# Moving work between engines and queues in a fused attention and two-MLP kernel: weights normalised on GpSimd in the first 16 steps, P·V one step later there, x loaded earlier, MLP2's first eviction ahead of MLP1's last outputs

## The chip, the cores and the metric

The kernel runs on one core of one Trainium2 chip. The metric is the device time of one execution in microseconds (us). All arithmetic is float32 on both sides of the comparison.

## The reference, cut to what matters

Four batches of eight heads, 576 positions, head size 64. Weights more than tau below the row's maximum are dropped before the softmax; the result, 2304 tokens by 512, passes two MLPs of 2048 hidden units.

```python
scores = scale * np.matmul(q, k.transpose(0, 1, 3, 2))
thresh = np.max(scores, axis=-1, keepdims=True) - tau
scores = np.where(scores >= thresh, scores, -1000000000.0)
attn = np.exp(scores - np.max(scores, axis=-1, keepdims=True))
attn = attn / (np.sum(attn, axis=-1, keepdims=True) + 1e-09)
x = np.matmul(attn, v)                      # then (B*S, H*D)
h = x @ w_in;  g = h * (1.0 / (1.0 + np.exp(-1.702 * h)));  x = g @ w_out      # MLP1
h = x @ w_in2; g = h * np.tanh(np.log1p(np.exp(h)));        y = g @ w_out2     # MLP2
```

## The kernel before, in words

Every float32 operand of a product is kept as a high part, rounded for TensorE's fast float32 format, and a low part, the remainder; a product is two or three matmuls of parts.

**Attention** runs as 144 steps, one block of 128 query rows of one head each (`STEPS`). The first 16 (`FRONT`) are the first 256 rows of the eight heads of batch 0, two steps per head; no MLP work runs beside them. Each engine has its own loop over the slots n = 0 to 146 and does its part of several steps in slot n, in the order in which the loop is written: TensorE the transpose of step n-2 (`pe_turn`), the scores of step n+1 (`pe_scores`) and, when a group of rows is complete, P·V for it (`pe_pv`); VectorE the threshold mask and row sum of step n-1 (`dve_mask`, `dve_inv`), the row maximum of step n (`dve_max`) and the low part of the transposed weights (`dve_p_lo`); ScalarE their high part (`act_p_hi`), the evictions, the high parts of k, q, v and of MLP weights (`act_w_hi`, one block every second slot), the normalisation of step n-1 (`act_norm`) and the exponential of step n (`act_exp`); GpSimd three one-column operations per step (`pool_row`) and low parts of k, v and weights. All DMAs are issued by SyncE's queue (SP), in the order of its own loop, in which a wait holds up all that follows.

**MLP1** works on nine chunks of 256 tokens. A chunk is eight "up" pieces and eight "down" pieces of 24 matmuls. 108 of the 144 pieces are spread over the slots (`PIECES_AT`, from `READY`), the last 36 follow after the steps (`ALONE`): the end of chunk 6, then chunks 7 and 8. A chunk begins with the load of its tokens from DRAM (`sp_x_load`, which waits for the stores of attention output and for the "up" pieces of the chunk before, whose buffer it takes), their high part (`act_x_hi`) and low part (`dve_x_lo`).

**MLP2** works on six chunks of 384 tokens in 24 groups of 512 hidden units. A group is an "up" of 48 matmuls (`pe_up2`), the copy out of PSUM and the clipping at 20 on VectorE (`dve_hidden`), exponential, logarithm and tanh on ScalarE, the gating (`dve_gate2`) and a "down" of 36 matmuls (`pe_down2`). TensorE's order is up 0, the last two pieces of MLP1, up 1, up 2, down 0, up 3, down 1, up 4. All ups write the same four banks of PSUM: up g waits until `dve_hidden` has copied group g-1. MLP2's weights come in 16 blocks (`W2_ORDER`), made into high and low part by ScalarE and VectorE, some beside MLP1's last pieces (`W2_WITH`), some behind the first groups (`W2_BEHIND`).

## Time and profile before

| | |
|---|---|
| three runs | 1269.24, 1275.47, 1275.65 us; median 1275.47 |
| the profiled execution | 1274.48 us, of which the profile's span is 1271.9 us |
| TensorE (PE) busy | 1137.1 us, 89% |
| VectorE (DVE) busy | 774.2 us, 61% |
| ScalarE (ACT) busy | 751.1 us, 59% |
| GpSimd (POOL) busy | 326.5 us, 26% |
| granted TensorE clock, mean | 0.953 |

Busy shares are means over stages: steps without MLP work (to about 120 us), steps with it (to 734 us), MLP1 alone (to 867 us), MLP2. Line numbers (L468) are those of the kernel before.

### The profile page before, as it was taken

To read this page: it belongs to the slowest core of one execution; us is meant where nothing else is said; L and a number is where in the kernel's file an instruction comes from. 1 tells how busy PE (TensorE), PEld (TensorE's weight loads), DVE (VectorE), ACT (ScalarE), POOL (GpSimd) and SP (SyncE) were. 2 spreads that over 40 slices of the span, in tenths; PEclk is the share of its full clock that TensorE was granted. 3 is DMA by queue.
4 is the path that set the end of the run, shared out by engine and by line. 5 is a ranking of instruction groups with operands and counts; after the bars stand their busy time and mean duration, and the time that the engine had idled before them with its cause. 6 is when DMAs were issued, how large, how long until landed. Compare 5 with 4: busy or idle time off the path is not lost.

```text
span 1271.9 us, 19607 instructions
## 1 busy us (share of the span) xinstructions
PE 1137.1 (89%) x7472; PEld 1074.6 (84%) x7472; DVE 774.2 (61%) x1396; ACT 751.1 (59%) x1024; POOL 326.5 (26%) x646
## 2 busy tenths in 40 slices
PE   4677898999998988999998979797999999999998
PEld 3566897998898987898998979797898998989897
DVE  4666877678887876688777724265544444434443
ACT  5767776676776766677666612154754545555553
POOL 4555554344434443344443300000000000000000
PEclk9867998899999998999999989899999999999999
DMA  7622213223123222223222010251000010100000
GB/s 223 194 69 69 63 44 97 65 74 92 57 60 111 75 56 80 64 78 99 62 81 74 19 36 1 95 196 51 25 25 25 1 50 1 33 19 25 25 26 25
DMA packets 95117, 81.48 MB, mean 64 GB/s; under 512 B 47664, under 2 KB 80432, under 8 KB 95024
## 3 DMA queue, kind: packets, MB, share of 16 engines
q1 hardware_dynamic: 95024, 80.24, 21.5%
q8 instruction: 59, 0.97, 0.3%
q14 instruction: 34, 0.28, 0.1%
HBM read 66.06 MB, written 14.16 MB: 63 GB/s over the span
## 4 chain that ended last, share of the span: by engine, by line
PE 60%; DVE 16%; ACT 10%; DMA 7%; issue 5%; POOL 0%; SPq 0%; ACTq 0%; DVEq 0%
PE ps_s L660 15%; PE ps_r L555 11%; PE ps_r L683 8%; PE ps_r L576 6%; DMA k_ll_raw<-in_k 5%; PE ps_t L683 4%; PE ps_t L440 4%; PE ps_r L453 4%; PE ps_s L431 4%; PE ps_t L576 3%; DVE e_buf L493 3%; ACT e_buf L468 2%; DVE neg_max L485 2%; DVE pt_lo L506 2%; ACT e_buf L461 2%
## 5 line engine op out<-in xcount | busy, mean ns | idle before, releaser
L440 PE MATMUL ps_t<-ident,e_buf 128*128 128x128 f32 x720 | 117.2, 299 | 66.7 <-DVE pt_lo L506 41.3
L493 DVE SCALAR_TENSOR_TENSOR e_buf<-ps_s,thr,e_buf 128x576 f32<-128x576 f32 x144 | 117.2, 814 | 82.3 <-ACT e_buf L461 80.7
L555 PE MATMUL ps_r<-x_hi,wi_lo 128*128 128x256 f32 x544 | 161.6, 297 | 1.2 <-DVE g_lo_raw L594 0.7
L440 PEld LDWEIGHTS ps_t<-ident,e_buf 128*128 128x128 f32 x720 | 91.0, 154 | 78.6 <-ACT e_buf L468 51.4
L555 PE MATMUL ps_r<-x_lo,wi_hi 128*128 128x256 f32 x544 | 156.5, 288 | 0.0
L555 PE MATMUL ps_r<-x_hi,wi_hi 128*128 128x256 f32 x544 | 156.2, 287 | 0.0
L523 POOL TENSOR_SCALAR thr<-neg_max,tau_sb 128x1 f32<-128x1 f32 x144 | 61.2, 425 | 358.9 <-DVE neg_max L485 358.7
L506 DVE TENSOR_TENSOR pt_lo<-ps_t,pt_hi 128x640 fp32r<-128x640 f32 x144 | 118.2, 821 | 51.0 <-ACT pt_hi L473 49.3
L473 ACT CAST pt_hi<-ps_t 128x640 fp32r<-128x640 f32 x144 | 100.0, 694 | 76.1 <-PE ps_t L440 73.3
L727 DVE COPY hidden<-ps_s 128x768 f32<-128x768 f32 x48 | 45.7, 957 | 161.5 <-PE ps_s L660 161.5
L756 ACT ACTIVATE m_lo_raw<-m_lo_raw 128x1536 f32<-128x1536 f32 x24 | 35.8, 1493 | 177.5 <-DVE m_lo_raw L734 177.5
L576 PE MATMUL ps_r<-g_hi,wo_lo 128*128 128x256 f32 x464 | 137.1, 296 | 3.0 <-DVE y_acc L618 1.4
L660 PE MATMUL ps_s<-x_hi,wi_lo 128*128 128x384 f32 x384 | 129.8, 338 | 9.5 <-DVE hidden L727 7.1
L576 PE MATMUL ps_r<-g_hi,wo_hi 128*128 128x256 f32 x464 | 132.9, 286 | 0.0
L576 PE MATMUL ps_r<-g_lo,wo_hi 128*128 128x256 f32 x464 | 132.8, 286 | 0.0
L660 PE MATMUL ps_s<-x_lo,wi_hi 128*128 128x384 f32 x384 | 129.1, 336 | 0.0
L660 PE MATMUL ps_s<-x_hi,wi_hi 128*128 128x384 f32 x384 | 129.1, 336 | 0.0
L468 ACT ACTIVATE e_buf<-e_buf,even_share,inv_sum 128x576 f32<-128x576 f32 x144 | 124.9, 867 | 3.1 <-DVE inv_sum L501 3.0
L431 PE MATMUL ps_s<-k_ll,q_st 128*128 128x288 f32 x320 | 101.5, 332 | 18.6 <-DVE e_buf L493 10.8
L453 PE MATMUL ps_r<-pt_lo,v_st 128*128 128x256 f32 (+1 forms) x320 | 99.3, 328 | 15.4 <-DVE pt_lo L506 15.4
L461 ACT ACTIVATE e_buf<-ps_s,neg_max 128x576 f32<-128x576 f32 x144 | 105.3, 731 | 7.1 <-DVE neg_max L485 6.9
L555 PEld LDWEIGHTS ps_r<-x_hi,wi_lo 128*128 128x128 f32 x544 | 107.1, 197 | 2.8 <-DVE g_lo_raw L594 1.8
(94 smaller groups left out, 3135.9 us busy)
## 6 DMA issues: line engine op xcount, KB each, us to landing
k_ll_raw<-in_k SPq DMA_DIRECT2D x64, 288.0 KB, 2.8
v_st_raw<-in_v SPq DMA_DIRECT2D x64, 160.0 KB, 3.0
wi_lo_raw<-in_moe_w_in SPq DMA_DIRECT2D x16, 512.0 KB, 5.0
wo_lo_raw<-in_moe_w_out SPq DMA_DIRECT2D x16, 512.0 KB, 5.4
q_raw<-in_q SPq DMA_DIRECT2D x32, 192.0 KB, 3.0
x_lo_raw<-x_scratch SPq DMA_DIRECT2D x9, 512.0 KB, 4.3
x_scratch<-y_acc SPq DMA_DIRECT2D x9, 512.0 KB, 3.5
x_lo_raw<-x_scratch SPq DMA_DIRECT2D x6, 768.0 KB, 4.6
```

The costliest lines, as they stand in the source:

```text
L431: mm = pe.matmul(ps_s[:, 2 * (n % 2) + half, 0:HS], q_st[u % 2][:, q_cols(hd, i)], kk[u % 2][:, cols], start=t == 0, stop=t == len(todo) - 1)
L440: mm = pe.transpose(t_flat[:, j * P:(j + 1) * P], e_buf[n % 3][:, j * P:(j + 1) * P], ident[:, :])
L453: mm = pe.matmul(bank[:, 0:w], v_st[u % 2][:, j, :], pt[:, j, :], start=j == 0 and part == 0, stop=j == NJ - 1 and part == 1)
L461: act.activation(halves(e_buf[n % 3][:, 0:S]), scores(n), ACT.Exp, bias=neg_max[:, n % 4:n % 4 + 1], scale=1.0).then_inc(s["exped"], 1)
L468: act.activation(e, e, ACT.Identity, bias=even_share[:, n % 4:n % 4 + 1], scale=inv_sum[:, n % 4:n % 4 + 1]).then_inc(s["normed"], 1)
L473: act.copy(pt_of(n)[0], turned_tile(n)).then_inc(s["p_hi"], 1)
L493: dve.scalar_tensor_tensor(out=e, in0=scores(n), scalar=thr[:, c], in1=e, op0=ALU.is_ge, op1=ALU.mult, accum_out=row_sum[:, c]).then_inc(s ...
L506: dve.tensor_tensor(lo, turned_tile(n), hi.bitcast(F32), ALU.subtract).then_inc(s["p_lo"], 1)
L555: mm = pe.matmul(bank[:, part * CH:(part + 1) * CH], wi[w][:, k, f * P:(f + 1) * P], x[:, k, :], start=t == 0, stop=t == 3 * KT - 1)
L576: mm = pe.matmul(bank[:, part * CH:(part + 1) * CH], wo[w][:, f, d * P:(d + 1) * P], g[:, at_:at_ + CH], start=t == 0, stop=t == 11)
L660: mm = pe.matmul(ps_s[:, u, 0:CH2], wi[w][:, k, f * P:(f + 1) * P], x[:, k, :], start=t == 0, stop=t == 3 * KT - 1)
L683: mm = pe.matmul(down2_banks[tt], g_[:, fl, tt * P:(tt + 1) * P], wo[w][:, f, :], start=j == 0 and fl == 0 and step == 0, stop=j == NG - 1 ...
```

## The change

**Normalisation.** In steps 0 to 15 `pool_norm` does on GpSimd what `act_norm` did, ahead of `pool_row`, with a semaphore of its own that `pe_turn` waits on.

**P·V.** In slots 0 to 17 TensorE does the scores of step n+1 ahead of P·V, and ScalarE, VectorE and SP evict and store its result a slot later.

**Slots.** `READY` is one later, so that pieces are spread from slot 23 on, not 22; chunks 0, 1, 3 and 5 start a slot later. x is loaded four slots ahead of its chunk, not three.

**MLP1 alone.** The x load of chunks 7 and 8 is issued when the last "up" of the chunk before is done, ahead of the y store, and its parts are made one piece earlier.

**MLP2's start.** `dve_hidden(0)` comes ahead of the evictions of MLP1's last two pieces; four weight blocks move from beside those pieces to behind group 0, and the last two from behind group 1 to behind group 2.

```diff
-READY = [GROUPS[g][4] + 7 for g in CHUNK_GROUP]
+READY = [GROUPS[g][4] + 8 for g in CHUNK_GROUP]
...
         def pe_turn(pe, n):
-            pe.wait_ge(s["normed"], n + 1)
+            if n < FRONT:
+                pe.wait_ge(s["normed_first"], n + 1)
+            else:
+                pe.wait_ge(s["normed"], n - FRONT + 1)
...
+        def pool_norm(pool, n):
+            e = e_buf[n % 3][:, 0:S]
+            pool.wait_ge(s["inverted"], n + 1)
+            pool.wait_ge(s["share_ready"], n + 1)
+            pool.tensor_scalar(e, e, inv_sum[:, n % 4:n % 4 + 1], even_share[:, n % 4:n % 4 + 1], ALU.mult,
+                               ALU.add).then_inc(s["normed_first"], 1)
...
-                   enumerate(((0, 0), (0, 1), (1, 2), (2, 4), (4, 6), (6, 8), (8, 10), (10, 12)))}
-        W2_BEHIND = {0: W2_ORDER[12:14], 1: W2_ORDER[14:16]}
+                   enumerate(((0, 0), (0, 1), (1, 2), (2, 4), (4, 6), (6, 8)))}
+        W2_BEHIND = {0: W2_ORDER[8:12], 1: W2_ORDER[12:14], 2: W2_ORDER[14:16]}
...
+                if n < FRONT + 2:
+                    if n >= 2:
+                        pe_turn(pe, n - 2)
+                    pe_scores(pe, n + 1)
+                    if n - 3 in GROUP_AT:
+                        pe_pv(pe, GROUP_AT[n - 3])
+                    continue
...
-                if 0 <= n - 1 < N:
+                if FRONT <= n - 1 < N:
                     act_norm(act, n - 1)
...
-                if k in CHUNK_START:
-                    dve_x_lo(dve, CHUNK_START[k])
+                if k == len(PIECES) - 2:
+                    dve_hidden(dve, 0)
...
-                    if START_SLOT[c] is not None and START_SLOT[c] - 3 == n:
+                    if START_SLOT[c] is not None and START_SLOT[c] - 4 == n:
                         sp_x_load(sp, c, stores)
+            sp_x_load(sp, PIECES[ALONE[0]][1] // QUARTERS + 1, stores)
             for k in ALONE:
-                if k in CHUNK_START:
-                    sp_x_load(sp, CHUNK_START[k], stores)
+                if PIECES[k][0] == "up" and PIECES[k][1] % PAIRS == PAIRS - 1 and chunk_of(PIECES[k]) < CHUNKS - 1:
+                    sp_x_load(sp, chunk_of(PIECES[k]) + 1, stores)
```

Where the instructions stand, at three places. **ScalarE and GpSimd in two steps of the front.** The numbers behind names tell buffers apart; `pt_hi` is the high part of the transposed weights, `e_buf` the exponentials, `pv_half_sb` the evicted half of P·V. ScalarE before:

```order
L473 CAST pt_hi<-ps_t 128x5x128
L481 COPY pv_half_sb<-ps_r 64x256
L403 CAST v_st_67<-v_st_raw 128x5x64
L355 CAST wi_hi<-wi_lo_raw 128x4x256
L468 ACTIVATE e_buf_73<-e_buf_73,even_share,inv_sum 128x576
L461 ACTIVATE e_buf_71<-ps_s,neg_max 128x576
L473 CAST pt_hi<-ps_t 128x5x128
L377 CAST k_hh_62<-k_ll_raw 128x576
L391 ACTIVATE q_st_60<-q_raw_58 128x256
L468 ACTIVATE e_buf_71<-e_buf_71,even_share,inv_sum 128x576
L461 ACTIVATE e_buf_72<-ps_s,neg_max 128x576
```

ScalarE of the change, the same two steps:

```order
L476 CAST pt_hi<-ps_t 128x5x128
L403 CAST v_st_67<-v_st_raw 128x5x64
L355 CAST wi_hi<-wi_lo_raw 128x4x256
L464 ACTIVATE e_buf_71<-ps_s,neg_max 128x576
L476 CAST pt_hi<-ps_t 128x5x128
L484 COPY pv_half_sb<-ps_r 64x256
L377 CAST k_hh_62<-k_ll_raw 128x576
L391 ACTIVATE q_st_60<-q_raw_58 128x256
L464 ACTIVATE e_buf_72<-ps_s,neg_max 128x576
```

GpSimd of the change in two steps of the front; before, the rows of L539 are not there:

```order
L539 TENSOR_SCALAR e_buf_71<-e_buf_71,inv_sum,even_share 128x576
L526 TENSOR_SCALAR thr<-neg_max,tau_sb 128x1
L529 TENSOR_SCALAR none_in<-thr,neg_max 128x1
L532 TENSOR_SCALAR even_share<-none_in 128x1
L408 TENSOR_TENSOR v_st_69<-v_st_raw,v_st_69 128x5x64
L366 TENSOR_TENSOR wi_lo<-wi_lo_raw,wi_hi 128x2x256
L539 TENSOR_SCALAR e_buf_72<-e_buf_72,inv_sum,even_share 128x576
```

The two normalisations (L468) have left ScalarE for GpSimd, where they stand ahead of the threshold of the next step, and the P·V eviction has moved from the step with v and the weight block to the step with k and q.

**SP's queue from the last attention stores to the weights of MLP2.** `x_pair` is attention output, `y_acc` the output of a chunk of MLP1. Before:

```order
L1016 DMA x_scratch<-x_pair 64x320
L639 DMA x_scratch<-y_acc 512x1x256
L635 DMA x_lo_raw<-x_scratch 128x4x256
L639 DMA x_scratch<-y_acc 512x1x256
L635 DMA x_lo_raw<-x_scratch 128x4x256
L351 DMA wi_lo_raw<-in_moe_w_in 128x4x256 x4
```

The change:

```order
L1051 DMA x_scratch<-x_pair 64x320
L645 DMA x_lo_raw<-x_scratch 128x4x256
L649 DMA x_scratch<-y_acc 512x1x256
L645 DMA x_lo_raw<-x_scratch 128x4x256
L649 DMA x_scratch<-y_acc 512x1x256
L351 DMA wi_lo_raw<-in_moe_w_in 128x4x256 x4
```

Each of the two loads of x (chunks 7 and 8) has moved ahead of the store of the chunk that is being finished.

**VectorE where MLP1 ends and MLP2 begins.** `wi_lo` and `wo_lo` are low parts of MLP2's weight blocks, `hidden` the copy out of PSUM. Before:

```order
L703 TENSOR_TENSOR wo_lo<-wo_lo_raw,wo_hi 128x1024 x2
L618 SCALAR_TENSOR_TENSOR y_acc<-ps_r,y_acc 128x512
L703 TENSOR_TENSOR wi_lo<-wi_lo_raw,wi_hi 128x4x256 x2
L618 SCALAR_TENSOR_TENSOR y_acc<-ps_r,y_acc 128x512
L703 TENSOR_TENSOR wo_lo<-wo_lo_raw,wo_hi 128x1024 x2
L727 COPY hidden_88<-ps_s 128x768 x2
L734 TENSOR_SCALAR m_lo_raw<-hidden_88 128x1536
L703 TENSOR_TENSOR wo_lo<-wo_lo_raw,wo_hi 128x1024 x2
L727 COPY hidden_89<-ps_s 128x768 x2
```

The change:

```order
L713 TENSOR_TENSOR wo_lo<-wo_lo_raw,wo_hi 128x1024 x2
L737 COPY hidden_88<-ps_s 128x768 x2
L744 TENSOR_SCALAR m_lo_raw<-hidden_88 128x1536
L628 SCALAR_TENSOR_TENSOR y_acc<-ps_r,y_acc 128x512 x2
L713 TENSOR_TENSOR wi_lo<-wi_lo_raw,wi_hi 128x4x256 x2
L713 TENSOR_TENSOR wo_lo<-wo_lo_raw,wo_hi 128x1024 x2
L737 COPY hidden_89<-ps_s 128x768 x2
```

The first group's copy and clipping have moved ahead of MLP1's last two evictions and of four weight blocks; those four now stand in a row between group 0 and group 1.

## Rows read from the trace of the kernel before

**Rows 1.** Waits of TensorE: waiting line, awaited line, total us, times, longest

```profile
PE ps_t L440 <- DVE pt_lo L506: 41.3, 29, 4.2
PE ps_t L440 <- ACT e_buf L468: 25.3, 15, 3.1
PE ps_t L555 <- DVE x_lo L627: 17.0, 2, 8.5
```

**Rows 2.** Busy us: PE, PEld, DVE, ACT, POOL (count); granted clock, DMA share, GB/s

```profile
30.00:60.00 30.00, 19.99 (x89) 17.07 (x88) 19.74 (x45) 21.19 (x34) 17.69 (x31) 0.89 0.69 216
```

**Rows 3.** Chain of waits in the front: start, us, what

```profile
15.95 1.34 PE ps_s L431 x4
...
60.16 0.84 DVE e_buf L493 x2
...
62.91 1.30 PE ps_t L440 x5
64.21 2.15 PE ps_r L453 x10
```

**Rows 4.** Timeline of ScalarE in the front: start, us, instruction

```profile
31.13 0.69 ACT L473 CAST pt_hi<-ps_t 128x640 fp32r<-128x640 f32 x1 [0.65 <-PE ps_t L440]
...
32.61 0.86 ACT L468 ACTIVATE e_buf<-e_buf,even_share,inv_sum 128x576 f32<-128x576 f32 x1
33.37 0.73 ACT L461 ACTIVATE e_buf<-ps_s,neg_max 128x576 f32<-128x576 f32 x1
...
81.61 0.73 ACT L461 ACTIVATE e_buf<-ps_s,neg_max 128x576 f32<-128x576 f32 x1
```

**Rows 5.** Timeline of GpSimd

```profile
0.71 0.20 POOL L955 MEMSET ident<- 128x128 f32 x1 [0.29 <-POOLq L1074]
...
53.23 1.55 POOL L383 TENSOR_TENSOR k_ll<-k_ll_raw,k_hh 128x288 fp32r<-128x288 f32 x2
...
58.67 1.27 POOL L366 TENSOR_TENSOR wi_lo<-wi_lo_raw,wi_hi 128x512 fp32r<-128x512 f32 x1
```

**Rows 6.** Timeline of ScalarE where chunk 4 of MLP1 is prepared

```profile
482.46 1.04 ACT L623 CAST x_hi<-x_lo_raw 128x1024 fp32r<-128x1024 f32 x1 [5.41 <-DMA x_lo_raw<-x_scratch]
```

**Rows 7.** Chain of waits at the start of chunk 8

```profile
804.08 4.65 DMA x_lo_raw<-x_scratch
...
808.75 1.05 ACT x_hi L623
...
811.11 7.45 PE ps_t L555 x48
818.56 5.76 PE ps_r L555 x48
```

**Rows 8.** Timeline of TensorE at the start of chunk 7

```profile
753.57 0.58 PE L555 MATMUL ps_t<-x_hi,wi_lo 128*128 128x256 f32 x1 [8.53 <-DVE x_lo L627]
```

**Rows 9.** Timeline of VectorE, attention's last eviction

```profile
734.02 0.48 DVE L516 TENSOR_TENSOR x_pair<-ps_r,pv_half_sb 64x320 f32<-64x320 f32 x1 [0.61 <-ACT pv_half_sb L481]
```

**Rows 10.** Timeline of TensorE, first matmuls of MLP2's ups 1 and 2

```profile
871.20 0.41 PE L660 MATMUL ps_s<-x_hi,wi_lo 128*128 128x384 f32 x1 [4.01 <-DVE hidden L727]
...
884.39 0.41 PE L660 MATMUL ps_s<-x_hi,wi_lo 128*128 128x384 f32 x1 [3.06 <-DVE hidden L727]
```

**Rows 11.** Timeline of ScalarE at MLP2's start

```profile
872.94 1.49 ACT L756 ACTIVATE m_lo_raw<-m_lo_raw 128x1536 f32<-128x1536 f32 x1 [14.60 <-DVE m_lo_raw L734]
...
879.94 1.98 ACT L698 CAST wo_hi<-wo_lo_raw 128x1024 fp32r<-128x1024 f32 x2
```

**Rows 12.** Timeline of VectorE at MLP2's start

```profile
881.01 2.36 DVE L703 TENSOR_TENSOR wo_lo<-wo_lo_raw,wo_hi 128x1024 fp32r<-128x1024 f32 x2 [8.10 <-ACT wo_hi L698]
...
895.85 2.36 DVE L703 TENSOR_TENSOR wo_lo<-wo_lo_raw,wo_hi 128x1024 fp32r<-128x1024 f32 x2 [4.78 <-ACT wo_hi L698]
```

**Rows 13.** Chain of waits in MLP2's first chunk

```profile
909.53 0.97 DVE hidden L727
...
918.18 8.59 PE ps_s L660 x48
```

More of the change, by code:

```diff
@@ L226, in thresholded_attention_two_mlps @@
                  "q_hi k_hi v_hi q_lo k_lo v_lo w_hi w_lo w_lo_too w2_lo "
-                 "qk_done maxed thr_ready flagged share_ready exped masked eps_ready inverted normed turned "
+                 "qk_done maxed thr_ready flagged share_ready exped masked eps_ready inverted normed_first normed turned "
                  "p_hi p_lo pv_done pv_half pv_sum "
@@ L793, in thresholded_attention_two_mlps, with chunk_before @@
         W2_WITH = {downs_alone[n]: W2_ORDER[a:b] for n, (a, b) in
-                   enumerate(((0, 0), (0, 1), (1, 2), (2, 4), (4, 6), (6, 8), (8, 10), (10, 12)))}
-        W2_BEHIND = {0: W2_ORDER[12:14], 1: W2_ORDER[14:16]}
+                   enumerate(((0, 0), (0, 1), (1, 2), (2, 4), (4, 6), (6, 8)))}
+        W2_BEHIND = {0: W2_ORDER[8:12], 1: W2_ORDER[12:14], 2: W2_ORDER[14:16]}
+        def chunk_before(k):
+            kind, n = PIECES[k][:2]
+            c = n // QUARTERS + 1
+            return c if kind == "down" and n % QUARTERS == 3 and PIECES[k][2] == 0 and c < CHUNKS else None
         @block.tensor
@@ L803, in _ @@
             for n in range(N + 3):
-                turn_first = n < FRONT + 2
-                if turn_first and 0 <= n - 2 < N:
-                    pe_turn(pe, n - 2)
+                if n < FRONT + 2:
[5 more added lines that the diff above has]
+                    continue
                 if n - 3 in GROUP_AT:
                     pe_pv(pe, GROUP_AT[n - 3])
-                if not turn_first and 0 <= n - 2 < N:
+                if n - 2 < N:
                     pe_turn(pe, n - 2)
@@ L846, in _ @@
                     act_g_hi(act, pair)
+                if n < FRONT + 2 and n - 4 in GROUP_AT:
+                    act_pv(act, GROUP_AT[n - 4])
                 for u in K_PREP.get(n, []):
@@ L850, in _ @@
                     act_q_hi(act, u)
-                if n - 3 in GROUP_AT:
+                if n >= FRONT + 2 and n - 3 in GROUP_AT:
                     act_pv(act, GROUP_AT[n - 3])
@@ L869, in _ @@
                 kind = PIECES[k][0]
-                if k in CHUNK_START:
-                    act_x_hi(act, CHUNK_START[k])
                 if kind == "up":
@@ L880, in _ @@
                     last = []
+                    c = chunk_before(k)
+                    if c is not None:
+                        act_x_hi(act, c)
                     if PIECES[k][1] == QUARTERS * CHUNKS - 2 and PIECES[k][2] == 0:
@@ L913, in _ @@
                     dve_p_lo(dve, n - 2)
-                if n - 3 in GROUP_AT:
+                if n < FRONT + 2 and n - 4 in GROUP_AT:
+                    dve_pv(dve, GROUP_AT[n - 4])
+                if n >= FRONT + 2 and n - 3 in GROUP_AT:
                     dve_pv(dve, GROUP_AT[n - 3])
@@ L935, in _ @@
                     dve_y(dve, *PIECES[k][1:])
+                    c = chunk_before(k)
+                    if c is not None:
+                        dve_x_lo(dve, c)
                     if PIECES[k][1] == QUARTERS * CHUNKS - 2 and PIECES[k][2] == 0:
@@ L942, in _ @@
                     dve_rows(dve, g // NG - 1)
-                dve_hidden(dve, g)
                 if g >= 1:
+                    dve_hidden(dve, g)
                     dve_gate2(dve, g - 1)
@@ L960, in _ @@
             for n in range(-1, N):
+                if 0 <= n - 1 < FRONT:
+                    pool_norm(pool, n - 1)
                 if n >= 0:
@@ L987, in sp_v, with groups_summed @@
             sp.dma_start(v_raw[u % 2][:, :, D:P], vt[b, h]).then_inc(v_in[u % 2], 16)
+        def groups_summed(n):
+            return [GROUP_AT[m] for m in ([n - 4] if n < FRONT + 2 else [n - 3]) if m in GROUP_AT]
         @block.sync
@@ L1012, in _ @@
                         sp_v(sp, u + 2)
+                for g in groups_summed(n):
                     sp.wait_ge(s["pv_sum"], g + 1)
@@ L1021, in _ @@
                 for c in range(CHUNKS):
-                    if START_SLOT[c] is not None and START_SLOT[c] - 3 == n:
+                    if START_SLOT[c] is not None and START_SLOT[c] - 4 == n:
                         sp_x_load(sp, c, stores)
+            sp_x_load(sp, PIECES[ALONE[0]][1] // QUARTERS + 1, stores)
             for k in ALONE:
-                if k in CHUNK_START:
-                    sp_x_load(sp, CHUNK_START[k], stores)
+                if PIECES[k][0] == "up" and PIECES[k][1] % PAIRS == PAIRS - 1 and chunk_of(PIECES[k]) < CHUNKS - 1:
+                    sp_x_load(sp, chunk_of(PIECES[k]) + 1, stores)
                 if PIECES[k][0] == "down" and PIECES[k][1] % QUARTERS == 3 and PIECES[k][2] == 1:
```

## The prediction

> **What bounds the kernel now.** I read the waits of TensorE over the whole span first, since it is the busiest engine, and then its stages. [rows 1] name three waits that this change touches: 41.3 us for the low part of the transposed weights, 25.3 us for the normalised weights, and 17.0 us, in two waits only, for the low part of x. The last are the starts of chunks 7 and 8.
>
> The first 16 steps are bound by no engine: in 30 us of them ScalarE is busy 21.2 us, TensorE 20.0, VectorE 19.7, GpSimd 17.7, at a granted clock of 0.89 [rows 2]. What sets the pace is a loop through all of them. From step 5 to step 15 the exponential comes from 33.37 to 81.61 us [rows 4], 9.65 us for two steps. I followed the chain of waits for one such pair: the mask on VectorE, a transpose on TensorE, P·V (2.15 us), then ScalarE's evictions, its weight block, the normalisation and the exponential [rows 3, 4]. After the steps TensorE is dense except at three places: chunks 7 and 8 and the first two groups of MLP2 [rows 7, 8, 10].
>
> **The front, steps 0 to 16.** The change takes two normalisations per pair of steps from ScalarE, 0.76 us each by the distance of two starts in [rows 4], and puts scores ahead of P·V. The loop that is left, for two steps: scores of an odd step 1.34, P·V 2.15, transpose 1.30 [rows 3]; on ScalarE high part, k and q 1.48 (31.13 to 32.61, [rows 4]) and the P·V eviction, which I take at 0.3; exponential 0.73 [rows 4]; mask 0.84 [rows 3]; hand-overs 0.1. That is 8.2 us. P·V is still in this loop, since the next transpose stands behind it. A granted clock at its upper level would shorten the matmuls' part, so 8.2 is not a floor of its own.
>
> GpSimd gets the two normalisations. Its own load is 17.69 us in 30, that is 5.7 per pair of 9.65 us [rows 2], and I add 0.5 for the gaps between its instructions, which depend on one another: 6.2. It has never run this operation here. From below I bound one by ScalarE's 0.76 [rows 4]. From above by GpSimd's own two-tensor subtraction: 288 columns take 0.78 (half of 1.55) and 512 take 1.27 [rows 5], 2.2 ns a column, so 576 columns take 1.41. In between, a fill of 128 columns takes 0.20 [rows 5], in proportion 0.90. The normalisation reads one tensor, so it is nearer to the last: 0.90, and 0.1 of gap. GpSimd then needs 6.2 + 2.0 = 8.2 us per pair, the same as the loop. With 0.76 it is 7.9, with 1.41 it is 9.2.
>
> The Trainium skill's page "GPSIMD Engine Reference", section 8 (Key points), speaks against this move: for elementwise work VectorE is structurally about twice as fast as GpSimd. Its section 4.1 (Engine selection) softens that for operations with one input, which it calls roughly line-rate. By the first rule a normalisation would take about 1.5 us, and the sum would be some 5 us worse than mine; by the second it would be mine. No run here shows the operation on GpSimd yet.
>
> I take 8.3 us per pair, since two loops of equal length disturb one another. Five pairs save 5 × 1.35 = 6.8. Up to step 5 the normalisations of steps 0, 2 and 4 leave the path (2.3) and part of the first P·V (about 0.7), 3.0 in all. The front gives **10 us**, between 4 (9.2 per pair: 2.2 + 3.0, less a little) and 13 (7.9, and a start that gains more). What is late next is GpSimd: behind its normalisation stand the threshold of the next step, which the mask waits for, and low parts of k and weights. VectorE and SP get the P·V result a slot later; the buffers of two groups alternate, so nobody waits for it.
>
> **The slots, 17 to 146.** Slot 22 loses its piece and the 108 pieces fall closer. TensorE's work is the same; one light slot comes in, one goes out. I charge 1 us, between -1 and +8: this stage is made of many near-ties. The earlier load pays where ScalarE sat 5.41 us in front of the high part of x [rows 6]. There the load had been queued directly behind a store whose landing it waits for. But k for the next steps was queued behind the same load and must still come, so I count 3 of the 5.4. In chunk 6 the load moves to such a place behind a store, but its use is two slots away; k stands behind it, for which I charge nothing, up to 3. Sum for the stage: **-2 us**, from -6 to +8.
>
> **Chunks 7 and 8.** In chunk 8 the load starts after the last eviction of chunk 7; it takes 4.65 us, the parts of x 2.36 (808.75 to 811.11), and TensorE starts after that [rows 7]. Now the load is issued when the last "up" of chunk 7 is done, with four "down" pieces of 5.76 / 2 = 2.88 us [rows 7] still to do on TensorE, 11.5 us. Load and parts need 7.0, so all is ready. In chunk 7 attention's stores must land first: the last eviction ends at 734.50 [rows 9], TensorE runs out at 753.57 - 8.53 = 745.04 [rows 8]. Of these 10.5 us load and parts take 7.0, so the store has 3.5 to be issued and to land; the store is a sixth of the load in size, so I cost this wait at nothing, 2 us at most. TensorE's clock is also low after such a gap: 48 matmuls take 7.45 us in place of 5.76 [rows 7], 1.7 us, and I take 2 for the other. Sum 17.0 + 1.7 + 2 = **21 us**, from 17 to 22.
>
> **MLP2's start.** Up 0 ends two pieces (5.76 us) before TensorE runs out at 871.20 - 4.01 = 867.19 [rows 10], so at 861.4. Its copy no longer waits behind VectorE's weight blocks: copy 0.97 [rows 13] and clipping, about 1, end at 863.5. Up 1 follows at once, 4.0 us earlier, and without its low clock: it took 871.20 to 881.33 (884.39 - 3.06), 10.1 us, where 8.59 is usual [rows 10, 13]; it ends at 875.8. ScalarE needs 7.0 us from the exponential to the first weight block [rows 11], so its blocks begin at 870.5, VectorE's part 1.07 behind (879.94 to 881.01), and now there are four at 1.18 [rows 11, 12]: until 876.3. Then come the copy of group 1 and, 1.1 us later (883.3 to 884.39), up 2 at about 877.4 instead of 884.39: 7 us gained.
>
> That is not kept. The last two blocks now stand behind group 1's gating in front of group 3's copy. One round from blocks to blocks takes 895.85 - 881.01 = 14.84 us [rows 12]; group 1's copy at 876.3 gives group 2's at 891.1 and group 3's at 906.0, some 3 us after up 3 is done. Its second half, at 906.8, is what was at 909.53 before; 8.65 us later x of the second chunk is ready and up 4 starts [rows 13]: at 915.5 instead of 918.18. From up 2 to up 4 TensorE took 33.8 us (884.39 to 918.18), so it has run out at 877.4 + 33.8 = 911.2 and stands 4.3 us. Behind a gap of 4.01 us the 48 matmuls took 1.5 us more than usual, as worked out above; I take 0.7 of it. So **2 us** remain, from 1 to 3.
>
> The Trainium skill's page "TensorE: Matmul & The Clock Gate", Part 1, says that the array's default is the throttled clock and that activity releases it. By that rule the new gap costs the 1.5 us, and the trace agrees after 4.01 us.
>
> **Sum.** 10 + 2 + 21 + 2 = 35 us. The profiled execution took 1274.5 us (span 1271.9 and 2.6 around it) and is 1.0 below the median of the runs, so 1239.5 by the profile and 1240 to 1241 by the median. I predict 1240.
>
> **Rivals.**
> - GpSimd becomes the bound of the front: the normalisation takes 1.4 us or more, a pair 9.2, the front saves 4 to 5. For it: its only wide operations here go at 2.2 ns a column. Against: they read two tensors. Time 1246. It decides from about 1.1 us per normalisation. Chance 0.2.
> - The slots after step 17 fall worse: where pieces of two or three meet in a slot and the k load comes late, each of seven chunks loses 1 to 2 us, 10 in all. For it: ScalarE stood 5.41 us at one such place [rows 6]. Against: the same work, one slot on. Time 1250. Chance 0.12.
> - The four blocks in a row don't delay group 3, because ScalarE catches up: up 4 keeps the 7 us; or TensorE's clock stays up in the front. Time 1231 to 1235. Chance 0.08.
> - The loads of chunks 7 and 8 are not early after all, since SP stands at another wait: 10 us less for one of them, 1250. The order shows nothing ahead of them but stores. Chance 0.05.
> - Slower than before: the normalisation is very slow on GpSimd. The other parts give 25 us; to be 6 slower the eight pairs must lose 31, a pair take 13.5, one normalisation 3.6 us, four times the fill's rate. Time 1281 and up. Chance 0.02.
> - The forecast, 1235 to 1245: 0.53.
>
> **How the numbers follow.** 1240 is the likeliest case. The bounds of the terms give 1274.5 - (13 + 6 + 22 + 3) = 1230 and 1274.5 - (4 - 8 + 17 + 1) = 1260; both ends together are unlikely. From 1229 to 1251 I hold the forecast, the first three rivals and part of the fourth, some 8 in 10. Three runs before span 6.4 us, 0.5%, about what this kernel's measurement can tell from no change. Faster by more than that (below 1269): 0.96; within: 0.02; slower: 0.02.
>
> **What the profile of the changed kernel would show.** TensorE's wait for the low part of x: from 17.0 us to below 2. The exponentials of steps 5 and 15 about 41.5 us apart, not 48.2; GpSimd's normalisation near 0.9 us. No wait of 5 us before the high part of x in chunk 4. MLP2: up 1 directly behind MLP1's last piece, a gap of 1 to 2 us before up 2 and a new one of 4 to 5 before up 4. I am wrong if the first 90 us shrink by less than 5 us, if slots 17 to 146 take longer than 1 us more than before, or if the new gap isn't there.

## The result and the profile after

The changed kernel takes 1234.66 us (median of 4 runs, 1232.36 to 1236.55), the kernel before 1272.43 in the same series (4 runs, 1269.24 to 1275.65). The ratio is 0.970 (0.966 to 0.974). The profiled execution took 1233.13 us, its span is 1231.2, 40.7 us less than the 1271.9 of before; the mean granted clock is 0.968.

I cut both spans at the starts of the same pieces of work, read from the timelines: exponentials of steps 5, 15, 17 and 143, and the first matmul of MLP2's ups 0 and 5.

| stretch | before | after | difference | predicted |
|---|---|---|---|---|
| start to step 17 | 90.69 | 78.30 | -12.4 | -10 |
| of it step 5 to step 15 | 48.24 | 39.66 | -8.6 | -6.8 |
| step 17 to step 143 | 632.17 | 625.68 | -6.5 | -2 |
| step 143 to up 0 (chunks 7, 8) | 130.10 | 108.42 | -21.7 | -21 |
| up 0 to up 5 (MLP2's start) | 81.85 | 81.68 | -0.2 | -2 |

The differences add up to 40.8 us, all of the gain. The page after, first part (busy us, share of the span, instructions):

```profile
PE 1120.8 (91%) x7472; PEld 1060.3 (86%) x7472; DVE 778.0 (63%) x1396; ACT 738.2 (60%) x1008; POOL 338.8 (28%) x662
```

Waits of TensorE after, over the whole span (waiting line, awaited line, total us, times, longest):

```profile
PE ps_t L443 <- DVE pt_lo L509: 41.0, 32, 4.3
PE ps_s L431 <- DVE e_buf L496: 16.8, 19, 3.2
PE ps_t L443 <- ACT e_buf L471: 8.0, 4, 5.2
PE ps_s L670 <- DVE x_lo L726: 6.7, 5, 4.8
PE ps_t L443 <- POOL e_buf L539: 4.6, 3, 1.8
PE ps_s L670 <- DVE hidden L737: 1.6, 1, 1.6
```

Against [rows 1]: the low part of the weights is waited for as before. The normalised weights cost 8.0 us from ScalarE and 4.6 from GpSimd, where 25.3 stood. The two waits for the low part of MLP1's x are gone from the list.

**The front.** Window 30 to 60 us (PE, PEld, DVE, ACT, POOL; clock, DMA share, GB/s), which answers to [rows 2]:

```profile
30.00:60.00 30.00, 20.31 (x106) 17.64 (x106) 25.79 (x56) 21.35 (x36) 27.34 (x46) 0.80 0.67 213
```

More is done in the window (106 matmuls, not 89), and GpSimd is now busy 27.34 of 30 us. The granted clock in this window differs between executions (0.59 in run 4, which has the old front, 0.89 in run 12, which has the new one) and doesn't follow the pace: steps 5 to 15 take 48.4 us in run 4 at 0.59 and 48.2 in the profile before at 0.89. First the instructions of the normalisation's line (shortest/median/longest ns, then the first and last start), then a piece of the chain of waits in the front, both of after:

```profile
L539 POOL TENSOR_SCALAR e_buf<-e_buf,inv_sum,even_share x16: 810/819/1186, 11.7 to 74.2; 128x576 f32<-128x576 f32 x16
```

```profile
46.01 0.82 POOL e_buf L539
...
46.92 0.28 POOL thr L526
...
47.28 1.11 POOL none_in L529
...
49.40 0.82 POOL k_ll L383
50.23 1.02 POOL e_buf L539
...
53.08 1.28 POOL wi_lo L366
54.36 0.80 POOL e_buf L539
```

Half of the normalisations take 0.82 us or less; 14.1 us for all 16 is a mean of 0.88. From 46 to 75 us the chain runs from one to the next through the one-column operations and low parts that stand behind it on GpSimd.

**MLP1's chunk 8 and MLP2's start.** Chain of waits after, against [rows 7, 13]:

```profile
760.72 5.76 PE ps_t L586 x48
766.48 5.76 PE ps_r L586 x48
772.24 5.76 PE ps_t L565 x48
...
812.56 8.34 PE ps_s L670 x48
...
872.88 1.76 DVE x_lo L726
...
874.68 11.35 PE ps_s L670 x48
```

Chunk 8's first "up" (L565) takes over from the last "down" (L586) at 772.24 without a pause and at full pace. The first matmul of up 4 on TensorE's timeline, and the window of these 48 matmuls:

```profile
874.68 0.69 PE L670 MATMUL ps_s<-x_hi,wi_lo 128*128 128x384 f32 x1 [4.77 <-DVE x_lo L726]
```

```profile
874.60:886.00 11.40, 11.32 (x49) 11.32 (x50) 0.99 (x2) 3.50 (x3) 0.00 (x0) 0.73 0.00 0
```

The new gap is there, 4.77 us (a gap of 0.49 stood at this place before), and up 4 then takes 11.35 us where 8.59 is usual, at a mean granted clock of 0.73. In finer windows of the same stretch:

```profile
874.00:876.00 2.00, 1.32 (x4) 1.32 (x5) 0.63 (x1) 1.98 (x2) 0.00 (x0) 0.50 0.00 0
876.00:878.00 2.00, 2.00 (x8) 2.00 (x7) 0.00 (x0) 1.99 (x2) 0.00 (x0) 0.50 0.00 0
...
882.00:884.00 2.00, 2.00 (x14) 2.00 (x13) 0.87 (x1) 0.00 (x0) 0.00 (x0) 1.00 0.00 0
```

TensorE, idle before, begins at the granted clock 0.50, that is 1.2 GHz, with 8 matmuls in 2 us, and ends at 1.00, that is 2.4 GHz, with 14.

### The profile page after: what moved, and what is told of

Its sections match the earlier page's. It is cut to its first block, busy times and chain, and to the rows that moved or that the text cites. A ratio compares the mean times of both kernels' runs of the same rounds, so it can differ in the third digit from the quotient of the medians.

```text
span 1231.2 us, 19607 instructions
## 1 busy us (share of the span) xinstructions
PE 1120.8 (91%) x7472; PEld 1060.3 (86%) x7472; DVE 778.0 (63%) x1396; ACT 738.2 (60%) x1008; POOL 338.8 (28%) x662
## 4 chain that ended last, share of the span: by engine, by line
PE 59%; DVE 15%; ACT 11%; DMA 7%; issue 5%; POOL 2%; SPq 0%; ACTq 0%; DVEq 0%
PE ps_s L670 15%; PE ps_r L565 12%; PE ps_r L693 8%; PE ps_r L586 7%; DMA k_ll_raw<-in_k 6%; PE ps_t L693 4%; PE ps_s L431 4%; PE ps_t L443 3%; PE ps_t L586 3%; PE ps_r L456 3%; DVE e_buf L496 3%; DVE pt_lo L509 2%; ACT e_buf L471 2%; ACT e_buf L464 2%; ACT pt_hi L476 2%
## 5 line engine op out<-in xcount | busy, mean ns | idle before, releaser
L565 PE MATMUL ps_r<-x_hi,wi_lo 128*128 128x256 f32 x544 | 160.9, 296 | 1.6 <-DVE g_lo_raw L604 1.1
L443 PE MATMUL ps_t<-ident,e_buf 128*128 128x128 f32 x720 | 112.6, 291 | 53.8 <-DVE pt_lo L509 41.0
L565 PE MATMUL ps_r<-x_lo,wi_hi 128*128 128x256 f32 x544 | 155.9, 287 | 0.0
L565 PE MATMUL ps_r<-x_hi,wi_hi 128*128 128x256 f32 x544 | 155.8, 286 | 0.0
L586 PE MATMUL ps_r<-g_hi,wo_lo 128*128 128x256 f32 x464 | 137.1, 295 | 7.9 <-DVE g_lo L615 3.8
L443 PEld LDWEIGHTS ps_t<-ident,e_buf 128*128 128x128 f32 x720 | 88.4, 150 | 63.0 <-ACT e_buf L471 28.3
L586 PE MATMUL ps_r<-g_lo,wo_hi 128*128 128x256 f32 x464 | 132.5, 285 | 0.0
L586 PE MATMUL ps_r<-g_hi,wo_hi 128*128 128x256 f32 x464 | 132.5, 285 | 0.0
L471 ACT ACTIVATE e_buf<-e_buf,even_share,inv_sum 128x576 f32<-128x576 f32 x128 | 111.0, 867 | 4.7 <-DVE inv_sum L504 4.4
L565 PEld LDWEIGHTS ps_r<-x_hi,wi_lo 128*128 128x128 f32 x544 | 106.4, 196 | 3.7 <-DVE g_lo_raw L604 1.7
L488 DVE TENSOR_REDUCE neg_max<-ps_s 128x1 f32<-128x576 f32 x144 | 107.3, 745 | 1.5 <-PE ps_s L431 1.5
```

The lines of the kernel that those rows point to most:

```text
L443: mm = pe.transpose(t_flat[:, j * P:(j + 1) * P], e_buf[n % 3][:, j * P:(j + 1) * P], ident[:, :])
L471: act.activation(e, e, ACT.Identity, bias=even_share[:, n % 4:n % 4 + 1], scale=inv_sum[:, n % 4:n % 4 + 1]).then_inc(s["normed"], 1)
L488: dve.tensor_reduce(neg_max[:, n % 4:n % 4 + 1], scores(n), AX.XY, ALU.max, negate=True).then_inc(s["maxed"], 1)
L565: mm = pe.matmul(bank[:, part * CH:(part + 1) * CH], wi[w][:, k, f * P:(f + 1) * P], x[:, k, :], start=t == 0, stop=t == 3 * KT - 1)
L586: mm = pe.matmul(bank[:, part * CH:(part + 1) * CH], wo[w][:, f, d * P:(d + 1) * P], g[:, at_:at_ + CH], start=t == 0, stop=t == 11)
```

## The experiments

Each ratio is to the kernel before on the same chip. "Step 17" is the start of its exponential, "the slots" step 17 to 143. A stretch is read from one profiled execution of the run. The whole times scatter by several us between executions, so small effects are read from the stretches. Diffs are cut to the lines that matter.

**1. Normalisation back on ScalarE, the rest as changed.**

```diff
-            if n < FRONT:
-                pe.wait_ge(s["normed_first"], n + 1)
-            else:
-                pe.wait_ge(s["normed"], n - FRONT + 1)
+            pe.wait_ge(s["normed"], n + 1)
...
-                if FRONT <= n - 1 < N:
+                if 0 <= n - 1 < N:
                     act_norm(act, n - 1)
...
-                if 0 <= n - 1 < FRONT:
-                    pool_norm(pool, n - 1)
```

> The changed kernel with the 16 normalisations back on ScalarE, all else as changed. Theory A (each part of the front change carries some of it): ScalarE's 0.76 us is back in the loop of two steps, once behind q of the odd step, so a pair takes 8.7 to 8.9 us instead of 7.9, the exponentials of steps 5 and 15 are 44 us apart instead of 39.7, and the kernel takes 5 to 6 us more than the changed one, about 1240. Theory B (only the order of P*V matters, ScalarE had slack): steps 5 to 15 stay at 40 us and the kernel at 1235.

Measured: 1239.41 us, ratio 0.971 (0.968 to 0.974). Steps 5 to 15 take 44.5 us, step 17 is at 84.8, 6.5 later than in the changed kernel; the slots take 623.6. Eight executions with the front as changed (the profile after, runs 3, 5 to 8, 11 and 12) have step 17 between 77.8 and 79.2, so the move itself is worth 5.6 to 6.9 us in the front. The ratio, 0.971 against 0.970, doesn't show it: the slots of this execution are 2.1 us shorter.

**2. P·V ahead of the scores again, evicted in the slot of before; normalisation on GpSimd.**

```diff
-                    pe_scores(pe, n + 1)
                     if n - 3 in GROUP_AT:
                         pe_pv(pe, GROUP_AT[n - 3])
+                    pe_scores(pe, n + 1)
...
-                if n < FRONT + 2 and n - 4 in GROUP_AT:
-                    act_pv(act, GROUP_AT[n - 4])
...
-                if n >= FRONT + 2 and n - 3 in GROUP_AT:
+                if n - 3 in GROUP_AT:
                     act_pv(act, GROUP_AT[n - 3])
...
-                if n < FRONT + 2 and n - 4 in GROUP_AT:
-                    dve_pv(dve, GROUP_AT[n - 4])
-                if n >= FRONT + 2 and n - 3 in GROUP_AT:
+                if n - 3 in GROUP_AT:
                     dve_pv(dve, GROUP_AT[n - 3])
```

> The changed kernel with P*V ahead of the scores again in the first 18 slots, its eviction and store in the slot of before, and the normalisation still on GpSimd. Theory A: the chain through mask, maximum, low part, transpose, P*V and weight block is back but without a normalisation, so a pair takes 8.7 us and steps 5 to 15 44 us; the kernel takes 4 to 6 us more than the changed one. Theory B: the front is back at 9.6 us a pair, 48 us, and the kernel takes 9 us more.

Measured: 1235.49 us, ratio 0.970 (0.966 to 0.973). Steps 5 to 15 take 43.0 us, step 17 is at 80.7, 2.4 later. Against step 17 at 90.69 before, the normalisation alone gives 10.0 us, the new place of P·V alone 5.9 (from run 1), both 12.4: they overlap. That they do because both shorten one loop is my reading. The stretch came out near theory A's 44 us. The whole time did not: theory A expected 4 to 6 us more than the changed kernel, and 2.4 are there at step 17, none in the ratio.

**3. MLP2's start as before: `dve_hidden(0)` behind MLP1's last evictions, the weight blocks beside the last pieces.**

```diff
-                   enumerate(((0, 0), (0, 1), (1, 2), (2, 4), (4, 6), (6, 8)))}
-        W2_BEHIND = {0: W2_ORDER[8:12], 1: W2_ORDER[12:14], 2: W2_ORDER[14:16]}
+                   enumerate(((0, 0), (0, 1), (1, 2), (2, 4), (4, 6), (6, 8), (8, 10), (10, 12)))}
+        W2_BEHIND = {0: W2_ORDER[12:14], 1: W2_ORDER[14:16]}
...
-                if k == len(PIECES) - 2:
-                    dve_hidden(dve, 0)
...
+                dve_hidden(dve, g)
                 if g >= 1:
-                    dve_hidden(dve, g)
```

> The changed kernel with MLP2's start as it was: group 0's copy behind MLP1's last evictions, weight blocks where they stood. Theory A (what is gained before up 2 is given back before up 4 by the wait for x and by the clock behind it): no difference, within 1 us of the changed kernel; from up 0 to the end of up 4 73.7 us either way. Theory B (the part is worth the 3 us by which up 4 starts earlier): 3 us more than the changed kernel.

Measured: 1234.12 us, ratio 0.967 (0.964 to 0.970), no different from the changed kernel. Up 0 to up 5 takes 81.84 us. Waits of TensorE in this run from up 0 to up 5:

```profile
PE ps_s L670 <- DVE hidden L737: 5.9, 2, 4.0
PE ps_s L670 <- DVE x_lo L726: 0.5, 1, 0.5
```

The two old gaps are back and the new one is gone: this part of the change swaps them.

**4. The kernel before, with the early loads of chunks 7 and 8 alone.**

```diff
+            sp_x_load(sp, PIECES[ALONE[0]][1] // QUARTERS + 1, stores)
             for k in ALONE:
-                if k in CHUNK_START:
-                    sp_x_load(sp, CHUNK_START[k], stores)
+                if PIECES[k][0] == "up" and PIECES[k][1] % PAIRS == PAIRS - 1 and chunk_of(PIECES[k]) < CHUNKS - 1:
+                    sp_x_load(sp, chunk_of(PIECES[k]) + 1, stores)
...
-                if k in CHUNK_START:
-                    act_x_hi(act, CHUNK_START[k])
...
+                    c = chunk_before(k)
+                    if c is not None:
+                        act_x_hi(act, c)
```

> The kernel before with one part of the change: x of chunks 7 and 8 loaded when the last up piece of the chunk before is done, its parts made one piece earlier. Theory A (the two waits of 8.5 us and the low clock behind them all go): 21.7 us less than before, about 1251, with no wait of TensorE for the low part of x. Theory B (chunk 7 still waits for attention's last stores): 11 to 15 us less.

Measured: 1248.33 us, ratio 0.979 (0.976 to 0.983). Step 143 to up 0 takes 108.42 us, as in the changed kernel, so these two loads give 21.7 us on their own. The median is 26.3 us below before; 4.3 of the difference between the two profiles lie ahead of step 143 (step 17 is 1.1 earlier, the slots 3.3 shorter), where the two programs are the same, and count as scatter.

**5 and 6. The last two weight blocks behind group 4 instead of group 2; in run 6 also three blocks behind group 0 and three behind group 1.**

```diff
-        W2_BEHIND = {0: W2_ORDER[8:12], 1: W2_ORDER[12:14], 2: W2_ORDER[14:16]}
+        W2_BEHIND = {0: W2_ORDER[8:12], 1: W2_ORDER[12:14], 4: W2_ORDER[14:16]}   # run 5
+        W2_BEHIND = {0: W2_ORDER[8:11], 1: W2_ORDER[11:14], 4: W2_ORDER[14:16]}   # run 6
```

> The changed kernel with the last two weight blocks of MLP2 behind group 4 instead of group 2. Theory A (they hold up group 3's copy, and with it x of the second chunk, TensorE for 4.8 us and its clock for 2.8 more): the gap before up 4 falls below 1 us, up 4's 48 matmuls take 8.6 us instead of 11.35, and from up 0 to up 5 it takes 75.5 us instead of 81.7; the kernel takes 6 us less. Theory B (the blocks hold up another copy wherever they stand): the gap moves to up 5 or up 6 and the time stays.

> As the kernel with the last two blocks behind group 4, and three blocks each behind groups 0 and 1 instead of four and two. Theory A: the wait before up 2 (1.6 us) loses a block, 1.2 us, and nothing comes in its place, 7 us less than the changed kernel in all, up 0 to up 5 74.5 us. Theory B: the third block behind group 1 delays group 2's copy and up 3 waits 1 us: same as without it.

Measured: 1226.79 us, ratio 0.963 (0.959 to 0.967), and 1227.15 us, 0.963 (0.960 to 0.967). Up 0 to up 5 takes 74.7 and 73.5 us, where the changed kernel took 81.7. Chain of waits at up 4, run 5:

```profile
872.14 1.76 DVE x_lo L726
...
873.94 8.59 PE ps_s L670 x48
```

Waits of TensorE at MLP2's start, run 6:

```profile
PE ps_s L670 <- DVE x_lo L726: 1.0, 2, 0.5
PE ps_s L670 <- DVE hidden L737: 0.5, 1, 0.5
```

Without the gap, up 4 takes 8.59 us again. The blocks behind group 2 caused the gap. Executions with these blocks as changed take 80.2 to 81.7 us for the stretch, so gap and low clock together cost 5.6 to 7.1 us; run 6, which also shortens the gap before up 2 from 1.65 to 0.51 us, is 6.7 to 8.2 below them. Between the two versions the stretch differs by 1.2 us, the times don't. The rest of the span behind up 5 is 337.1 us in every run, so the gap didn't move on to a later group.

**7. `READY` one earlier again (the pieces' slots as before), the load still four slots ahead.**

```diff
-READY = [GROUPS[g][4] + 8 for g in CHUNK_GROUP]
+READY = [GROUPS[g][4] + 7 for g in CHUNK_GROUP]
```

> The changed kernel with READY as before, so that pieces are spread from slot 22 on, x still loaded four slots ahead. Between the exponentials of steps 17 and 143 the kernel before took 632 and 629 us in two executions, kernels with the changed slots 624, 626, 627 and 628. Theory A (the earlier load of x made the difference): 624 to 628. Theory B (the later slots made it): 629 to 632.

Measured: 1236.90 us, ratio 0.972 (0.967 to 0.977); the slots take 626.7 us. Beside the early load the shift does nothing that can be seen: nine executions with the slots as changed take 623.6 to 629.6 us.

**8. The load three slots ahead again, `READY` as changed.**

```diff
-                    if START_SLOT[c] is not None and START_SLOT[c] - 4 == n:
+                    if START_SLOT[c] is not None and START_SLOT[c] - 3 == n:
```

> The changed kernel with x loaded three slots ahead of its chunk as before. Theory A (the gain at chunk 4 and the loss at chunk 6 are both the place of the load in SP's queue): steps 93 to 95 take 14.4 to 15.2 us again instead of 11.3 to 12.2, steps 129 to 131 13.0 instead of 14.7. Theory B (the slots' shift made them): 11.3 and 14.7 stay.

Measured: 1249.44 us (2 runs), ratio 0.978 (0.976 to 0.981), 18 us slower than the changed kernel on the same chip (run 12), which neither theory had. The slots take 640.9 us; the loss against run 12 comes in four pieces, at steps 41, 77, 94 and 113, of 4 to 6 us each, of which step 94's is partly made up again behind it. These are chunks 1, 3, 4 and 5. Against the slots of before (632.2 and 628.9 us in two executions), which have the same lead but not the shift, it is 9 to 12 us. The two places that the theories were about, steps 93 to 95 with 13.9 us and 129 to 131 with 13.5, come out near theory A and outside its figures. Wait of ScalarE before the high part of x over the whole span, and SP's queue and ScalarE at the first of these places:

```profile
ACT x_hi L633 <- DMA x_lo_raw<-x_scratch: 27.3, 7, 6.1
```

```profile
192.22 0.33 SPq L1004 DMA_DIRECT2D k_ll_raw<-in_k  x1
...
193.24 0.64 SPq L1051 DMA_DIRECT2D x_scratch<-x_pair  x1
197.74 0.56 SPq L645 DMA_DIRECT2D x_lo_raw<-x_scratch  x1
```

```profile
202.02 1.04 ACT L633 CAST x_hi<-x_lo_raw 128x1024 fp32r<-128x1024 f32 x1 [5.88 <-DMA x_lo_raw<-x_scratch]
```

The load stands directly behind a store of attention output that was queued behind loads of k and v, and SP waits 4.5 us until it has landed. The load itself takes another 4.26 us. At the other three places SP waits 2.6 to 2.7 us for the store (two stores at chunk 4), twice with k and v just as close ahead, so what is queued ahead doesn't explain the 4.5 by itself; ScalarE waits 4.0, 4.9 and 4.0 us for x there. In run 12 the same load is issued earlier, at

```profile
186.72 0.56 SPq L645 DMA_DIRECT2D x_lo_raw<-x_scratch  x1
```

2.1 us behind the store of the group before, and lands 5 us ahead of the high part of x. The wait for x is 8.2 us in 2 places there, those of chunks 7 and 8, as in the profile after.

Runs 7, 8 and 12 and the kernel before make a table of slots (us):

| | load three slots ahead | load four slots ahead |
|---|---|---|
| `READY` as before | 632.2, 628.9 | 626.7 |
| `READY` one later | 640.9 | 623.6 to 629.6 |

The shift alone costs 9 to 12 us, and with both the cost is gone. The earlier load alone gives 2 to 6 us, which the scatter of the stretch could make up; at chunk 4's own place (steps 93 to 95) it gives 2.3 to 3.1 (12.15 us in run 7, 15.2 and 14.4 with the slots and the load of before).

**9. Even steps of the front normalised on GpSimd, odd ones on ScalarE.**

```diff
-            if n < FRONT:
-                pe.wait_ge(s["normed_first"], n + 1)
+            if n < FRONT and n % 2 == 0:
+                pe.wait_ge(s["normed_first"], n // 2 + 1)
+            elif n < FRONT:
+                pe.wait_ge(s["normed"], n // 2 + 1)
...
-                if FRONT <= n - 1 < N:
+                if FRONT <= n - 1 < N or 0 <= n - 1 < FRONT and (n - 1) % 2 == 1:
                     act_norm(act, n - 1)
...
-                if 0 <= n - 1 < FRONT:
+                if 0 <= n - 1 < FRONT and (n - 1) % 2 == 0:
                     pool_norm(pool, n - 1)
```

> The changed kernel with the odd steps of the front normalised on ScalarE and the even ones on GpSimd. Theory A (GpSimd, busy 27.3 us in 30, sets the pace of 7.93 us a pair): its load falls by 0.9 a pair, steps 5 to 15 take 36 to 38 us instead of 39.7. Theory B (the loop through scores, P*V, transpose and ScalarE is as long, 7.9 to 8.2): 39 to 42 us. If ScalarE's slack is what made the move pay, 44 us.

Measured: 1234.33 us, ratio 0.970 (0.966 to 0.974); steps 5 to 15 take 38.7 us. The eight executions with the front as changed take 38.8 to 41.3 there, 39.6 in the mean, so this doesn't decide between the theories. Its window:

```profile
30.00:60.00 30.00, 19.49 (x108) 16.78 (x108) 25.07 (x57) 23.23 (x39) 24.96 (x42) 0.83 0.66 209
```

GpSimd is relieved (24.96 us, not 27.34), and the pace gains 0.8 us in ten steps against that mean. The chain of waits of this run, one pair of steps:

```profile
40.76 1.33 PE ps_s L431 x4
42.08 2.13 PE ps_r L458 x10
44.22 1.07 PE ps_t L445 x5
...
47.33 0.75 ACT e_buf L466
48.10 0.84 DVE e_buf L498 x2
...
48.98 1.33 PE ps_s L431 x4
```

Here it has left GpSimd and goes through scores, P·V, transpose, ScalarE's eviction with k and q, exponential and mask, from scores to scores in 8.22 us. That is the other loop. In this run the chain keeps off GpSimd from 34 to 57 and from 63 to 75 us and is on it in between; in the profile after, GpSimd holds it without a break from 46 to 75. So GpSimd isn't the only bound.

**10. GpSimd made longer: behind each normalisation of the front a fill of 576 columns of a buffer that is not in use then. It adds work and leaves none out.**

```diff
                 if 0 <= n - 1 < FRONT:
                     pool_norm(pool, n - 1)
+                    pool.memset(y_acc[:, 0:3, 0:192], 0.0)
```

> The changed kernel with one operation more on GpSimd behind each of the 16 normalisations, a fill of 576 columns of a buffer that is not yet in use. Theory A (GpSimd sets the pace of the front): the fill's whole time, 0.6 to 0.9 us twice a pair, is added to the 7.9 us, steps 5 to 15 take 46 to 49 us. Theory B (another loop of about the same length sets it and GpSimd has 1 us of slack a pair): 40 to 44 us.

Measured: 1239.36 us (2 runs), ratio 0.971 (0.968 to 0.973), 7.8 us above the changed kernel on the same chip (run 12); steps 5 to 15 take 43.7 us.

```profile
43.22 0.57 POOL L991 MEMSET y_acc<- 128x576 f32 x1
...
47.66 0.59 POOL L991 MEMSET y_acc<- 128x576 f32 x1
```

Two fills with their gaps add 1.3 us to a pair of steps. The mean pair takes 8.74 us, where the eight executions without the fill have 7.8 to 8.3, 7.9 in the mean: 0.5 to 1.0 of the 1.3 us come through, 0.8 against the mean. So GpSimd had some slack, about 0.5 us per pair by the means, and what goes beyond it lengthens the front. The pairs of this one profile range from 7.2 to 10.6 us, so the slack is known roughly.

**11. The best: run 6 with the load of chunk 6 three slots ahead.**

```diff
-        W2_BEHIND = {0: W2_ORDER[8:12], 1: W2_ORDER[12:14], 2: W2_ORDER[14:16]}
+        W2_BEHIND = {0: W2_ORDER[8:11], 1: W2_ORDER[11:14], 4: W2_ORDER[14:16]}
...
-                    if START_SLOT[c] is not None and START_SLOT[c] - 4 == n:
+                    if START_SLOT[c] is not None and START_SLOT[c] - (3 if c == 6 else 4) == n:
```

> The kernel with three weight blocks each behind groups 0 and 1 and two behind group 4, and for chunk 6 alone x loaded three slots ahead again, behind k instead of ahead of it. Theory A (in chunk 6 the earlier load sits behind a store that has just been issued, and k behind it): steps 129 to 131 take 13.0 us instead of 14.7, the kernel 1 to 2 us less than with the blocks alone, about 1225. Theory B (the later k load is not what delays step 131): 14.7 us, no difference.

Measured: 1228.10 us, ratio 0.961 (0.959 to 0.964), the lowest ratio of all, though not clear of those of runs 5 and 6, and 3.5 us below the changed kernel on the same chip. Chunk 6's place (steps 129 to 131) takes 13.2 us instead of 14.5 to 15.1 as in every run with the load four ahead. Against runs 5 and 6 that 1.5 us can't be seen in the time. Up 0 to up 5 takes 73.5 us, 6.9 less than in run 12; the slots, in one profile each, take 3.1 more, which leaves about half of it in the times.

**12. The changed kernel again.**

> The changed kernel once more, on the chip of the others of this call. Both theories: 0.970 of before; steps 5 to 15 between 39 and 41 us, up 0 to up 5 81.7 us, steps 93 to 95 near 12.2 or 11.3 us, steps 129 to 131 near 14.7 us.

Measured: 1231.57 us, ratio 0.965 (0.963 to 0.967). Step 17 at 79.0, the slots 624.4, up 0 to up 5 80.4. With the profile after it gives two executions of one program: the slots differ by 1.3 us, up 0 to up 5 by 1.3 (the whole of it in up 4). Over all nine executions with the changed slots these took from 623.6 to 629.6 us, mean 626.9; the slots of before 632.2, and 628.9 in run 4.

## Why the prediction was right, point by point

**The front: mechanism right, size 2 us short, one price right by luck.** The term was 10 us (4 to 13), measured 12.4 between the two profiles, and 11.6 between the mean of the two executions with the old front and that of the eight with the new. In these means 2.2 us were gained up to step 5 (forecast 3.0), 8.7 from step 5 to step 15 (6.8), and 0.7 from step 15 to step 17, a pair that I had left out when I multiplied by five. The term that was mis-sized is the pair: taken at 8.3 us, because two loops of equal length would disturb one another, it takes 7.9, less than the 8.2 worked out for either loop.

The normalisation had been taken at 0.90 us and takes 0.88 in the mean, but the way there was wrong. I had scaled a fill of 128 columns in proportion to 576; run 10 shows that a fill of 576 columns takes 0.57 to 0.59 us, not 0.90. That the normalisation costs half as much again as the fill isn't in the working. GpSimd is busy 27.34 us in 30, 7.2 per pair, where the forecast had 7.5 and 0.7 of gaps. The rule on one-input operations in the Trainium skill's "GPSIMD Engine Reference", section 4.1 (Engine selection), agrees with these rows. The twofold time by its section 8 (Key points) isn't tested, since no run has this operation on VectorE; the 1.5 us that I drew from it did not come.

Two loops of nearly equal length, as forecast, are there: lengthening GpSimd's passes through in part (run 10), and relieving it hands most of the chain to the other, at 8.22 us for one round (run 9; forecast 8.2). The rival "GpSimd becomes the bound" had put a normalisation at 1.4 us and fell by that price, not by its mechanism.

**The slots: right in net.** The term was 2 us, the one pair of profiles shows 6.5. The means of two executions with the slots of before and nine with the changed ones differ by 3.7 (630.5 to 626.9), so some 3 of the 6.5 are scatter between executions. The 3 us at chunk 4 came: steps 93 to 95 take 12.2 us, not 15.2. Chunk 6, charged at nothing and up to 3, lost 1.7 (steps 129 to 131: 13.05 to 14.76), by the load of x that now stands ahead of k:

```profile
634.60 1.12 SPq L1051 DMA_DIRECT2D x_scratch<-x_pair  x2
...
638.52 0.56 SPq L645 DMA_DIRECT2D x_lo_raw<-x_scratch  x1
639.13 0.62 SPq L1004 DMA_DIRECT2D k_ll_raw<-in_k  x1
```

```profile
643.46 0.67 ACT L377 CAST k_hh<-k_ll_raw 128x576 fp32r<-128x576 f32 x1 [4.99 <-DMA k_ll_raw<-in_k]
```

These are SP's queue and ScalarE's timeline of after. Before, k stood ahead of x and landed 2.83 us after its issue, not 4.31, and ScalarE waited 3.25 us there:

```profile
658.43 0.33 SPq L974 DMA_DIRECT2D k_ll_raw<-in_k  x1
658.94 0.56 SPq L635 DMA_DIRECT2D x_lo_raw<-x_scratch  x1
```

Run 11 puts k first again and has 13.2 us. What failed is a step that I had not made: the slots' shift and the earlier load were costed apart, 1 us and 3 us. The load alone does give its 2.3 to 3.1 us at chunk 4 (run 7), but the shift alone costs 9 to 12 (run 8 against the slots of before), and it costs nothing beside the load. I had followed the queue at two chunks only; with the shift and the old lead three more loads, those of chunks 1, 3 and 5, come to stand behind a store, beside chunk 4's, which stood there before.

**Chunks 7 and 8: right.** 21 us (17 to 22), measured 21.7, and 21.7 from run 4 alone. In chunk 7 the store's landing is hidden, as costed.

```profile
721.84 1.05 ACT L633 CAST x_hi<-x_lo_raw 128x1024 fp32r<-128x1024 f32 x1 [6.09 <-DMA x_lo_raw<-x_scratch]
```

ScalarE waits 6.09 us for the load here, and TensorE, with "down" pieces left, doesn't wait at all (from 712 to 812 us its list of waits is empty).

**MLP2's start: mechanism right, the clock's term mis-sized.** The 2 us were made of 7 gained at up 2, 4.3 lost in a new gap before up 4 and 0.7 for the clock. The gap is 4.77 us, 4.3 longer than before; up 4 comes 2.9 us earlier behind up 0 than before (62.3 us, not 65.2), and up 2 came 7.2 us earlier, as forecast. But up 4 itself took 11.35 us in place of 8.59, 2.76 for the clock. In eight executions with this start it took 9.9 to 11.4 us, and up 0 to up 5 took 80.2 to 81.7 against 81.8 or 81.9 in all three with the old start: a gain of 0.1 to 1.6 us. I had taken half of the 1.5 us that the trace of before showed after a gap of 4.01 us, without a reason; it cost 1.3 to 2.8. The Trainium skill's "TensorE: Matmul & The Clock Gate", Part 1, says that the throttled clock is the default and activity releases it. The trace agrees, with a granted clock of 0.50 right behind the gap and 1.00 from 882 us on, and this gave no ground for the half.

**The rest.** The sum of the terms was 35 us, measured 40.7 in the profile. Of the forecast's signs in the profile all came: the wait for the low part of x gone, exponentials of steps 5 and 15 39.7 us apart (41.5 forecast), no 5-us wait at chunk 4, gaps of 1.65 before up 2 and 4.77 before up 4. The chances add up to 1, but the cases that I counted as lying between 1229 and 1251 have 0.93 and more, not 8 in 10. The wins and misses of the terms also balance in part: 1.6 us too little in the front and 1.7 in the slots by the means, 0.7 at chunks 7 and 8, against up to 2 too much at MLP2's start. What stays open is why executions with the same slots differ by up to 6 us in them; no run here isolates it.

## What to carry to other kernels

When a transfer that waits for earlier stores shares one issuing queue with other loads, walk the queue at every place where it is issued, for each edit alone and for both together: an edit that is free beside its partner cost 9 to 12 us without it. A wait that is moved instead of removed brings the clock's price with it; look whether the work behind it can move past the next use too, which here gave 7 to 8 us where the moved wait had left 0.1 to 1.6. Before handing an engine with spare time a new operation, count its load per round of the loop: here it paid although it left the engine 91% busy, and 1.3 us more per round would have cost about 0.8 of them.
